# One full-width k-v product per head pair instead of two half-width ones, with the features reordered

### What is the reference?

```python
for t in range(S):                       # B, H, S, D = 4, 8, 768, 48
    cur = einsum('bhd,bhe->bhde', u * kt, vt)
    y[:, :, t] = einsum('bhd,bhde->bhe', rt, state + cur)
    state = w[None, :, :, None] * state + einsum('bhd,bhe->bhde', kt, vt)
x = y.transpose(0, 2, 1, 3).reshape(3072, 384)
h = x @ w_in;  x = maximum(h, 0)**2 @ w_out          # d_ff = 2048
h = x @ w_in2; out = (h - tanh(h)) @ w_out2
```

### What was edited?

The features of a pair are reordered to 32 of head 0, 32 of head 1, 16 of head 0, 16 of head 1; v is padded so (zeros after each 16), and the rows of the first MLP's input weights follow on the host. k times v of a pair becomes one product of 128 by 112 columns in place of two of 64 by 48. It also computes k of one head times v of the other; those parts of the state meet zeros in `dec_tile` when it is multiplied. The state is no longer zeroed at the start, and `dec_tile` is filled by four copies in place of two.

```diff
-        state_all = own.take(B * PAIRS * 2 * D)
-        state = [x.rearrange("p (a e) -> p a e", a=PAIRS) for x in
-                 (state_all[:, b * PAIRS * 2 * D:(b + 1) * PAIRS * 2 * D] for b in range(B))]
+        state = [own.take(PAIRS * 2 * D).rearrange("p (a e) -> p a e", a=PAIRS) for _ in range(B)]
...
-            pool.memset(state_all, 0.0).then_inc(s_const, 1)
...
-                    for part, at, head in ((0, 0, 0), (1, 32, 0), (1, 48, 1), (2, 80, 1)):
+                    for part, at, head in ((0, 0, 0), (1, 32, 1), (2, 64, 0), (2, 80, 1)):
...
                     for a in range(PAIRS):
-                        for g in range(2):
-                            mm = pe.matmul(sc_ps(T)[HP * g:HP * g + HP, D * a:D * a + D],
-                                           k_of(T)[:, P * a + HP * g:P * a + HP * g + HP],
-                                           v[:, a, HP * g:HP * g + D], start=True, stop=True)
+                        mm = pe.matmul(sc_ps(T)[:, VW * a:VW * a + VW], k_of(T)[:, P * a:P * a + P], v[:, a, :],
+                                       start=True, stop=True)
                     mm.then_inc(s_kv, 1)
...
+                kv = sc_ps(T)[:, 0:PAIRS * VW].rearrange("p (a e) -> p a e", a=PAIRS)
                 st = state[T % B]
-                for g in range(2):
-                    rows, cols = slice(HP * g, HP * g + HP), slice(D * g, D * g + D)
-                    kv = sc_ps(T)[rows, 0:PAIRS * D].rearrange("p (a e) -> p a e", a=PAIRS)
-                    if T < TPB:
-                        ins = dve.tensor_tensor(st[rows, :, cols], kv, dec_tile[rows, :, cols], ALU.mult)
-                    else:
-                        ins = dve.tensor_tensor(st[rows, :, cols], kv, st[rows, :, cols], ALU.add)
-                    ins.then_inc(s_state if T < TPB and g == 1 else s_sum, 1)
-                if T >= TPB:
+                kv_wide, kv_rest = kv[:, :, 0:64], kv[:, :, 64:VW].rearrange("p a (x e) -> p a x e", e=16)[:, :, 0:3:2, :]
+                st_wide, st_rest = st[:, :, 0:64], st[:, :, 64:96].rearrange("p a (x e) -> p a x e", e=16)
+                if T < TPB:
+                    dec_wide = dec_tile[:, :, 0:64]
+                    dec_rest = dec_tile[:, :, 64:96].rearrange("p a (x e) -> p a x e", e=16)
+                    dve.tensor_tensor(st_wide, kv_wide, dec_wide, ALU.mult).then_inc(s_sum, 1)
+                    dve.tensor_tensor(st_rest, kv_rest, dec_rest, ALU.mult).then_inc(s_state, 1)
+                else:
+                    dve.tensor_tensor(st_wide, kv_wide, st_wide, ALU.add).then_inc(s_sum, 1)
+                    dve.tensor_tensor(st_rest, kv_rest, st_rest, ALU.add).then_inc(s_sum, 1)
                     dve.wait_ge(s_sum, TPB + 2 * (T - TPB + 1))
                     dve.tensor_tensor(st, st, dec_tile, ALU.mult).then_inc(s_state, 1)
...
-            for side, at, width in ((0, 0, D), (1, D, D)):
+            for side, at, width in ((0, 0, 32), (1, 32, 32), (0, 64, 16), (1, 80, 16)):
...
-            dve.wait_ge(s_const, 5)
+            dve.wait_ge(s_const, 4)
...
-    v_pad[..., 0:D] = v_rows[..., 0, :]
-    v_pad[..., HP:HP + D] = v_rows[..., 1, :]
+    v_pad[..., 0:32] = v_rows[..., 0, 0:32]
+    v_pad[..., 32:64] = v_rows[..., 1, 0:32]
+    v_pad[..., 64:80] = v_rows[..., 0, 32:48]
+    v_pad[..., 96:112] = v_rows[..., 1, 32:48]
...
-        "win1": quarters_in(inputs["moe_w_in"]), "wout1": quarters_out(inputs["moe_w_out"]),
+        "win1": quarters_in(inputs["moe_w_in"][feature_order()]), "wout1": quarters_out(inputs["moe_w_out"]),
```

More of the change, by code:

```diff
@@ L879, in _, with feature_order @@
                     keep_out(i)
+def feature_order():
+    order = []
+    for a in range(PAIRS):
+        for side in range(2):
+            order += [(2 * a + side) * D + d for d in range(32)]
+        for side in range(2):
+            order += [(2 * a + side) * D + 32 + d for d in range(16)]
+    return order
 def kernel(**inputs):
```

### What does the profiler show before the change?

One profiled execution on the slowest core, in us unless ns is written; L12 is line 12 of the kernel. 1 busy time (PEld: TensorE's weight loads), 2 busy tenths in 40 slices (PEclk: granted clock), 3 DMA queues, 4 the chain that ended last, 5 costly groups with the idle time before them and its releaser, 6 DMA issues.

```text
span 929.8 us, 14187 instructions
## 1 busy us (share of the span) xinstructions
PE 893.5 (96%) x5500; PEld 731.1 (79%) x5500; DVE 589.7 (63%) x787; ACT 453.4 (49%) x852; POOL 480.3 (52%) x371
## 2 busy tenths in 40 slices
PE   5889999999999999999999999999999999999998
PEld 5767788888888888878888788788788788788786
DVE  6377745645654554554356587687687687687675
ACT  3334323222322222232133687677677677677674
POOL 5444444425434542442346766566566566566564
PEclk8799999999999999999999999999999999999999
DMA  6343111211120121112023000000000000000000
GB/s 252 146 168 135 64 43 54 105 54 53 53 88 19 56 104 54 53 54 78 24 69 102 1 1 1 35 0 1 35 1 0 35 1 1 35 1 1 35 1 34
DMA packets 12163, 47.50 MB, mean 51 GB/s; under 512 B 1472, under 2 KB 1600, under 8 KB 12096
## 3 DMA queue, kind: packets, MB, share of 16 engines
q1 hardware_dynamic: 12096, 46.60, 13.5%
HBM read 41.88 MB, written 4.72 MB: 50 GB/s over the span
## 4 chain that ended last, share of the span: by engine, by line
PE 80%; DVE 8%; ACT 4%; POOL 3%; issue 3%; DMA 0%; POOLq 0%; DVEq 0%; ACTq 0%
PE acc L545 13%; PE acc L547 12%; PE acc L546 12%; PE hid L545 9%; PE hid L547 9%; PE hid L546 9%; PE sc L545 3%; PE sc L547 3%; PE sc L546 3%; PE sc L563 2%; PE y L591 2%; PE y L577 1%; POOL area L343 1%; POOL g_l L348 1%; PE sc L600 1%
## 5 line engine op out<-in xcount | busy, mean ns | idle before, releaser
L332 POOL TENSOR_TENSOR g_l<-g_f,g_h 128x512 fp32r<-128x512 f32 x96 | 131.6, 1372 | 273.0 <-ACT g_h L416 273.0
L545 PE MATMUL acc<-g_h,wout_h 128*128 128x512 f32 x576 | 230.3, 400 | 13.0 <-DVE x2T L843 10.1
L547 PE MATMUL acc<-g_h,wout_l 128*128 128x512 f32 x576 | 225.6, 392 | 0.0
L546 PE MATMUL acc<-g_l,wout_h 128*128 128x512 f32 x576 | 225.5, 391 | 0.0
L416 ACT ACTIVATE g_h<-g_f 128x512 fp32r<-128x512 f32 x96 | 60.7, 632 | 311.6 <-DVE g_f L766 295.2
L343 POOL TENSOR_TENSOR area<-area 128x512 f32<-128x512 f32 x96 | 125.6, 1309 | 120.7 <-ACT area L433 120.7
L545 PE MATMUL hid<-x_h,win_h 128*128 128x512 f32 x432 | 168.5, 390 | 1.3 <-DVE g_f L764 1.3
L546 PE MATMUL hid<-x_l,win_h 128*128 128x512 f32 x432 | 168.3, 390 | 0.0
L547 PE MATMUL hid<-x_h,win_l 128*128 128x512 f32 x432 | 168.1, 389 | 0.0
L764 DVE TENSOR_SCALAR g_f<-hid 128x512 f32<-128x512 f32 x96 | 66.2, 690 | 158.3 <-PE hid L547 155.7
L348 POOL TENSOR_TENSOR g_l<-g_f,g_h 128x512 fp32r<-128x512 f32 x96 | 131.3, 1368 | 27.8 <-ACT g_h L448 27.5
(11 more groups left out here) (103 smaller groups left out, 1142.3 us busy)
## 6 DMA issues: line engine op xcount, KB each, us to landing
x2T<-in_nat SPq DMA_DIRECT2D x13, 672.0 KB, 5.1
area<-in_nat SPq DMA_DIRECT2D x11, 672.0 KB, 4.7
x2T<-in_tt SPq DMA_DIRECT2D x12, 512.0 KB, 3.8
area<-in_tt SPq DMA_DIRECT2D x11, 512.0 KB, 3.5
out<-x2T SPq DMA_DIRECT2D x18, 256.0 KB, 2.1
x2T<-in_win SPq DMA_DIRECT2D x4, 768.0 KB, 8.2
x2T<-in_wout SPq DMA_DIRECT2D x4, 768.0 KB, 5.5
area<-in_win SPq DMA_DIRECT2D x4, 768.0 KB, 4.1
```

The source lines that it names most:

```text
L332: pool.tensor_tensor(g_l[:, m % 4, :], g_f[:, m % 2, :], g_h[:, m % 4, :].bitcast(F32), ALU.subtract).then_inc(s_gl1, 1)
L545: pe.matmul(dst, wh, xh, start=first, stop=False)
L546: pe.matmul(dst, wh, xl, start=False, stop=False)
L547: return pe.matmul(dst, wl, xh, start=False, stop=last)
```

### What were the times without the change?

| | |
|---|---|
| median of 3 runs | 931.55 us (931.23 to 934.19) |
| profiled execution | 931.55 us, span 929.8 us |
| TensorE busy | 893.5 us (96%) |
| VectorE busy | 589.7 us (63%) |
| ScalarE busy | 453.4 us (49%) |
| GpSimd busy | 480.3 us (52%) |

### What did the forecast say?

TensorE was taken to set the time: 4.8 us for 16 tiles between MLP products plus about 0.8 us at the start, 931.55 + 5.6, some absorbed, gave 936.8 us, range 933.8 to 939.5.

### What happened to the run time?

Change in run time: +0.61%.

The changed kernel takes 937.88 us (median of 6, 936.81 to 939.05) against 931.64 us for the kernel before: ratio 1.0061, 95% interval 1.0051 to 1.0072. It is slower by 0.6%. The profiled execution took 937.0 us, its span is 935.2 us.

The account below looks back on a forecast made before the run.

Parts of the forecast that it names:

- the spacing of whole-array float32 instructions: k times v products: instructions 109 ns apart for 128 columns, by columns 95 ns for 112, at most 101.
- Both of its totals: k times v products of a tile on TensorE: 0.48 us before, 0.76 to 0.81 us after.
- Its scaling by the columns moved: Wide k times v product: an instruction's time goes by columns, 109 ns for 128 becoming 95 ns for 112.
- the full 0.30 us for 16 tiles, 4.8 us: Sixteen of 20 tiles lie between MLP products of the filled TensorE; their longer k times v products add 4.8 us.
- some of it absorbed: Whole kernel: part of the added 5.6 us does not reach the end, giving 936.8 us.
- 0.8 us for the four tiles ahead of the MLP: Start: VectorE waits for k times v in at least two tiles, the fourth precedes the first MLP product; about 0.8 us.
- the 5.2 us of the forecast: Whole kernel: the forecast slowdown, from 931.55 + 5.6 us with some absorbed, to 936.8 us.
- What was held to cost nothing: Nothing expected from reordered score-times-v products, VectorE's adds (0.73 us for both), state zeroing on GpSimd, or four copies instead of two.
- The strongest way to the other side: k times v: hidden weight loads, 50 ns an instruction, 0.1 us a tile back, 930 us; chance of faster 0.05.

### Why was the prediction right?

**The main cause.** The k times v products of a tile hold TensorE (from their first instruction to the next MLP product) for 0.92 us in place of 0.60 us, in a stage in which TensorE hardly ever runs out of work. The holds read 0.60 or 0.61 us before and 0.92 us after in all 16 tiles between MLP products. The old kernel with only this product made wide took 937.4 us against 931.2, a ratio of 1.0061 (1.0042 to 1.0080), the same as the whole change with 1.0061. With all of the change but the wide product it took 932.6 us, ratio 1.0011, with 1 inside the interval.

**The price of the product.** The prediction took the spacing of whole-array float32 instructions from four transposes of 128 columns (109 ns apart), scaled it by the columns moved, and came to 0.28 to 0.33 us more a tile. The measured 0.32 us lies inside. Both of its totals were too low by about 0.12 us (0.48 for 0.60 us and 0.76 to 0.81 for 0.92 us), because it counted only the spacing of the instructions' starts and not the time until the next MLP product; in the difference that cancels. Its scaling by the columns moved is wrong, and did little harm because 112 is close to 128: that the number came out is in part luck. Four forms of the product were run, and the hold in one and the same tile was:

| | 48 columns moved | 112 columns moved |
|---|---|---|
| 64 weight columns, 16 instructions | 0.60 us | 0.91 us |
| 128 weight columns, 8 instructions | 0.91 us | 0.92 us |

The cheap corner needs both narrow weights and few moved columns. Widen either and the price is that of the full array, with half or double the number of instructions. The Trainium skill, TensorEngine Tiling (Array Packing), section When to Use Tiling, gives weights of 64 columns two-fold column tiling; the trace is in line with that where 112 columns are moved, since 16 half-width instructions take 0.91 us and 8 whole ones 0.92 us. The same page's section Instruction Overhead puts the overhead of a matmul at about 60 cycles, so that fewer columns save nothing below that. Here the saving is already nil between 112 and 48 columns with 128 weight columns, but 0.31 us a tile with 64.

**How much of it reaches the end.** The prediction charged the full 0.30 us for 16 tiles, 4.8 us. With the wide product in those 16 tiles only, the kernel took 936.65 us against 931.7, a ratio of 1.0048, or 4.5 us (2.9 to 6.1). The steps from tile to tile say that less of it is the product. The starts of the score products of tiles 8 and 9 show one tile's share. Before:

```profile
138.91 1.16 PE L563 MATMUL sc<-x2T 64*128 64x128 f32 x16
...
155.00 1.16 PE L563 MATMUL sc<-area 64*128 64x128 f32 x16
```

After:

```profile
141.10 1.16 PE L560 MATMUL sc<-x2T 64*128 64x128 f32 x16
...
157.46 1.16 PE L560 MATMUL sc<-area 64*128 64x128 f32 x16
```

16.09 us became 16.36 us: 0.27 us of the 0.32 us is kept. Of the difference, 0.03 us is that the MLP product behind it is followed sooner by the next (149.39 - 149.08 against 146.92 - 146.58). Some more was taken up by waits of TensorE for VectorE. They are summed here from the start of the MLP on; the columns are the line waited at, what was waited for, total us, times and the longest. Before:

```profile
PE sc L563 <- DVE x2T L719: 3.4, 2, 1.8
PE hid L545 <- DVE g_f L764: 1.3, 1, 1.3
PE sc L563 <- DVE area L719: 0.4, 2, 0.2
```

After:

```profile
PE sc L560 <- DVE x2T L714: 2.3, 2, 1.9
PE hid L542 <- DVE g_f L761: 1.4, 1, 1.4
```

The waits for the decayed r and k shrank from 3.8 to 2.3 us. With the wide product alone put into the old kernel they were 3.1 us. So the slack that the prediction called "some of it absorbed" was there: 0.7 us, all of it in the first few tiles of the stage. The other 0.8 us goes with a stretch of low clock, told below: three kernels were profiled with a slow first score product in the MLP, and all three read 2.3 us here. Sixteen tiles at 0.27 us, less 0.7 us, make about 3.6 us (an estimate from these rows) for the filled stage, against the 4.8 us of the prediction before its deduction.

**The start.** The prediction charged 0.8 us for the four tiles ahead of the MLP. The first MLP product started at 45.18 us instead of 44.16 in the profiled executions, 1.0 us later. With the wide product in only those four tiles the kernel took 934.0 us against 931.7, and by the ratio 1.4 us more (0.1 to 2.8). In the three profiles with narrow products at the start the first MLP product came at 43.73 to 44.16 us, in the four that moved 112 columns at 44.66 to 45.18 us, and in the one with 128 weight and 48 moved columns at 46.20 us. So the term is near 1 us, and its measurement is loose.

**The clock.** The prediction had no term for it, and the measured time holds one. In the changed kernel's profile the wait ahead of the first score product inside the MLP was followed by a lower granted clock. The stretches 56 to 76 us (length, TensorE busy, instructions, granted clock, DMA share, GB/s), before and then after:

```profile
56.00:76.00 20.00, 19.79 (x169) 1.00 0.27 102
```

```profile
56.00:76.00 20.00, 18.77 (x148) 0.91 0.26 96
```

That score product, after a wait of nearly the same length, took 2.04 us in place of 1.16 us; from 57.23 to 60.22 us the granted clock was 0.51, the lower of its two levels (1.2 GHz), and before the change 1.00 from 55.9 to 60.0 us:

```profile
57.23 2.04 PE L560 MATMUL sc<-x2T 64*128 64x128 f32 x16 [1.89 <-DVE x2T L714]
```

```profile
55.94 1.16 PE L563 MATMUL sc<-x2T 64*128 64x128 f32 x16 [1.75 <-DVE x2T L719]
```

The low stretch cost about 1.5 us up to the fourth MLP product behind it (60.64 us there against 57.83, less the 1.29 us by which the score began later), and the shorter waits gave part of it back.

Such stretches also follow waits of 2.0 us between the blocks of the second MLP, in the kernel before too. There TensorE works without a pause until the next wait, and the same work takes 65.1 us at full clock and 66.7 to 66.8 us with a low stretch in it, 1.6 us more. Two of these stretches of the kernel before, columns as above:

```profile
594.62:659.75 65.13, 65.13 (x287) 1.00 0.04 13
662.16:728.90 66.74, 66.74 (x288) 0.97 0.04 13
```

Counted from the start of the first MLP on, the profiled execution of the kernel before has two low stretches and that of the changed kernel three. The old kernel with only the wide product kept a granted clock of 1.00 over the tile stage, but had three low stretches in the second MLP. So each of these two profiles is longer than the one before the change by one low stretch and about 4 us:

| span against 929.8 us | after the change | wide product alone |
|---|---|---|
| first MLP product later | 1.0 us | 0.5 us |
| 16 tiles at 0.27 us | 4.3 us | 4.3 us |
| one more low stretch | 1.5 us | 1.6 us |
| shorter waits for VectorE | -1.5 us | -0.7 us |
| together | 5.3 us | 5.7 us |
| measured | 5.4 us | 5.7 us |

The product is therefore worth about 4 us (5.4 - 1.5 and 5.7 - 1.6), less than the 5.2 us of the forecast, and a low stretch that the forecast left out brought the time close to it. Here too the number was better than its parts. The three profiles without the wide product in the filled stage show two low stretches, the five with it three or four. With one profile of each kernel that does not show that the change brings them on; it is open.

**What was held to cost nothing did so.** The v times scores product with its columns in the new order took 1.06 us before and after. VectorE's adds took 0.70 us against 0.73 us. The four decay copies took 2.54 us against 2.13 us, yet VectorE's first mask, which waits for ScalarE, began at the same time, before and then after:

```profile
13.41 1.33 DVE L732 COPY_PREDICATED area<-x2T,sc 128x1024 f32<-128x1024 uint32 x1 [1.96 <-ACT area L402]
```

```profile
13.39 1.34 DVE L727 COPY_PREDICATED area<-x2T,sc 128x1024 f32<-128x1024 uint32 x1 [0.86 <-ACT area L399]
```

That agrees with the 932.6 us of the kernel with these parts and the narrow product.

**The strongest way to the other side** was that weight loads hide behind the running product, so that eight instructions cost 50 ns each and the kernel takes 930 us. They took 115 ns each (0.92 us / 8), and with only 48 columns to move they took as long. What sets this, the runs do not tell. All four forms load the same 1024 weight columns a tile (16 x 64 or 8 x 128), and one of them takes 0.60 us; the columns moved are 768 for the 0.60 us and 384, 896 and 1792 for the others. So neither sum alone gives the price.

### What carries over to other kernels?

Where TensorE is the bound, price a small float32 product by how long it holds the engine until the next one starts, not by its number of instructions: here 16 narrow instructions took 0.60 us and the 8 wide ones that replaced them 0.92 us. Two diagonal blocks of a pair are cheaper as two half-width products with few moved columns than as one full product whose other half is thrown away. Multiply the difference by the number of times that it lies between products of the filled engine, and look there for waits that can take it up. When a change is worth a few microseconds, count the low-clock stretches of both profiles before you compare them: here each was worth 1.5 to 1.6 us.

### What did the runs show of the hardware that was not expected?

- With 128 weight columns a float32 product of 128 rows held TensorE as long for 48 moved columns as for 112 (0.91 and 0.92 us for eight instructions).
- With 64 weight columns it held it 0.60 us for 48 and 0.91 us for 112 (sixteen instructions).
- The same work of TensorE in the second MLP, without a pause inside it, took 65.1 us at a granted clock of 1.00 and 66.7 to 66.8 us at 0.97, side by side in one execution, each time behind a wait of 2.0 us.
- The length of the wait did not decide it. One of 1.89 us was followed by a score product of 2.04 us in place of 1.16 us; one of 1.92 us at the same place, in the changed kernel with the narrow product, left the granted clock at 1.00.
